# New step lists for a chunked delta-rule stage, its first dense blocks moved into the last round, and weight rows reordered in DRAM

### Which function is being tuned?

```python
# 1. delta-rule attention: batch 4, heads 8, seq 768, head_dim 48
for t in range(S):
    kt, vt, bt = k_n[:, :, t], v[:, :, t], beta[:, :, t, None]
    y[:, :, t] = einsum('bhd,bhde->bhe', q[:, :, t], state)
    v_old = einsum('bhde,bhd->bhe', state, kt)
    state = state + bt[:, :, :, None] * einsum('bhd,bhe->bhde', kt, vt - v_old)
# 2. dense block on x = y as [3072, 384]
h = x @ w_in                                   # 384 -> 2048
g = h * tanh(log1p(exp(minimum(h, 20))))
x = g @ w_out                                  # 2048 -> 384
# 3. eight experts, every token through all of them, weights P from 8 Sinkhorn rounds
P = sinkhorn(x @ w_gate)
for e in range(8):
    out += P[:, e:e+1] * (maximum(x @ w1[e], 0) @ w2[e])
```

### Which lines change?

The one round list and the tail become three lists: `ATTENTION_HEAD` (first round), `ATTENTION_ROUND` (rounds 1 to 10) and `ATTENTION_LAST` (last round). Each PSUM bank now stands with its step behind a colon. The order of the steps is a new one on every engine; some small products that use a part of the array stand side by side (`B4.1 B4.3 B4.0`), and steps move between rounds. On the last round, the up products of the first two dense blocks (h0, h1) are cut into three parts each, placed among the merges, and written to banks of the attention stage; two instead of three weight pieces are split within attention. The masks are loaded over ScalarE's queue. The rows of w_in are brought into the stage's row order by transfers from DRAM to DRAM, two for each of the early k loads; the dense block then loads a whole piece with one transfer.

```diff
+ATTENTION_HEAD = {
+    "PE": (
+        "F1.1@0:2 F1.2@0:0 F1.0@0:3 F2.1@0:12 F2.2@0:30 F2.0@0:12 F1.3@0:0 F2.3@0:03 H.0@0 H.2@0 H.1@0 X0.2@0 "
...
+    "POOL": (
+        "sq@0 bk@0 "),
 ATTENTION_ROUND = {
     "PE": (
...
-        "T1.1 X1.2 Z1.0 T1.3 Q.1@-1 Z1.1 X2.0 T1.2 B4.2@-1 Z1.3 B4.3@-1 X2.1 Z1.2 T2.0 W.1@-1 X2.2 X2.3 Z2.0 "
-        "B4.1@-1 T2.1 T2.2 T2.3 X3.0 Z2.1 B1.3 Z2.2 T3.0 Z2.3 X3.1 F1.1@+1 F1.0@+1 X3.2 Z3.0 X3.3 T3.1 F1.3@+1 "
...
+        "B4.2@-1:1 T1.0 T1.2 Z0.3 X2.1 W.0@-1 T2.1 Z1.0 X1.3 Z1.2 W.1@-1 T1.3 Z2.1 X2.0 X2.2 B4.1@-1:0 B4.3@-1:3 "
+        "B4.0@-1:1 T2.0 Z1.3 X3.1 T2.2 B1.1:0 Z2.0 B1.2:2 X2.3 Z2.2 T3.1 F1.2@+1:0 T2.3 X3.0 X3.2 Z3.1 F1.1@+1:2 "
...
     "POOL": (
-        "ZZ.2 sq@+2 RT.3 bk@+1 RT.2 RT.1 kn@+1 RT.0 bv@+1 NT.1@+1 ZZ.1@+1 NT.0@+1 ZZ.0@+1 NT.3@+1 NT.2@+1 "
-        "ZZ.3@+1 "),
+        "sq RT.1@-2 kn@-1 RT.3@-2 RT.2@-2 bv@-1 NT.2@-1 NT.1@-1 NT.0@-1 ZZ.2@-1 ZZ.0@-1 ZZ.1@-1 bk NT.3@-1 "
+        "ZZ.3@-1 RT.0@-1 "),
...
-    "PE": {('B2', 2, 11): [(0, 'h')], 'end': [(1, 'h')]},
+ATTENTION_LAST = {
+    "PE": (
...
+        "Z2.1@11 W.0@10 X3.2@11 T3.0@11 X2.3@11 h0.0@11:3 T3.2@11 T2.3@11 h0.1@11 Z2.3@11 Z3.0@11 X3.1@11 "
+        "Z3.2@11 X3.3@11 h0.2@11 T3.3@11 X4.2@11 T3.1@11 X4.0@11 Z3.3@11 T4.2@11 B1.1@11:1 Z3.1@11 X4.3@11 "
...
+        "B1.0@11:1 T5.2@11 T5.3@11 X5.0@11 X5.1@11 Z5.3@11 Z5.2@11 T5.0@11 h1.0@11:0 res.3@11 T5.1@11 h1.1@11 "
+        "Z5.1@11 Z5.0@11 res.2@11 h1.2@11 corr.3@11 corr.2@11 res.1@11 res.0@11 B2.2@11:2 corr.1@11 B2.3@11:3 "
+        "corr.0@11 Q.1@11:1 W.1@11 B2.1@11:2 B2.0@11:3 Q.0@11:1 W.0@11 "),
...
+    def placed(engine):
+        yield from attention_order(ATTENTION_HEAD[engine])
+        for r in range(1, NW - 1):
+            for kind, g, ahead, banks in attention_order(ATTENTION_ROUND[engine]):
+                if 0 <= r + ahead < NW:
+                    yield kind, g, r + ahead, banks
+        yield from attention_order(ATTENTION_LAST[engine])
...
-        sp.dma_start(mask[:], masks).then_inc(masks_in, 16)
...
                 load_k(sp, n)
+                for i in (2 * (n - W), 2 * (n - W) + 1):
+                    if i < runs:
+                        move_rows(sp, i)
...
+        act.dma_start(mask[:], masks).then_inc(masks_in, 16)
...
+    def move_rows(sp, i):
+        m, at, source, row, size = RUNS[i]
+        to, rows = [x.rearrange("p (f m c) -> p f m c", f=FC, m=MC) for x in (w_rows[at:at + size], w_in[row:row + size])]
+        sp.dma_start(to[:, :, m], rows[:, :, source]).then_inc(rows_moved, 16)
...
     def sp_program(sp):
+        sp.wait_ge(rows_moved, 16 * len(RUNS))
         for read in attention.inputs_read:
             sp.wait_ge(*read)
         for n, (t, i) in enumerate(pieces):
             if n >= 2:
                 sp.wait_ge(wlo_ready, n - 1)
-            if t == 1:
-                sp.dma_start(stage[n % 2][:], w_out[:, i * PIECE * CH:(i + 1) * PIECE * CH]).then_inc(staged[n % 2], 16)
-                continue
-            for m, at, source, row, size in RUNS:
-                sp.dma_start(stage[n % 2][at:at + size, :].rearrange("p (f m c) -> p f m c", f=PIECE, m=MC)[:, :, m],
-                             w_in[row:row + size, :].rearrange("p (f m c) -> p f m c", f=FC, m=MC)[
-                                 :, i * PIECE:(i + 1) * PIECE, source]).then_inc(staged[n % 2], 16)
+            sp.dma_start(stage[n % 2][:], (w_rows, w_out)[t][:, i * PIECE * CH:(i + 1) * PIECE * CH]).then_inc(staged[n % 2], 16)
...
+        def up(tb, f, m):
+            at = bass.ds(tb * TB, TB)
+            return three(nc, h_of(tb, f)[:], [w[:, f, m, :] for w in w1],
+                         [x[:, m, at] for x in (x_hi, x_lo)], start=(m == 0), stop=(m == MC - 1))
+
+        def first_up(f, m):
+            if m == 0:
+                pe.wait_ge(wlo_ready, pieces.index((0, f // PIECE)) + 1)
+            last = up(0, f, m)
+            if m == MC - 1:
+                last.then_inc(h_done, 1)
```

More of the change, by code:

```diff
@@ L29 @@
 MERGES = [2, 4, 8, 16, 32, 64]
+ATTENTION_HEAD = {
[8 rows of a table added]
+    "ACT": (
[6 rows of a table added]
+    "DVE": (
[5 rows of a table added]
+    "POOL": (
+        "sq@0 bk@0 "),
+    "SP": (
+        "loadk@2 "),
+}
 ATTENTION_ROUND = {
     "PE": (
[7 rows of a table removed]
-    "ACT": (
[5 rows of a table removed]
[7 rows of a table added]
+    "ACT": (
[5 rows of a table added]
     "DVE": (
[4 rows of a table removed]
[4 rows of a table added]
     "POOL": (
-        "ZZ.2 sq@+2 RT.3 bk@+1 RT.2 RT.1 kn@+1 RT.0 bv@+1 NT.1@+1 ZZ.1@+1 NT.0@+1 ZZ.0@+1 NT.3@+1 NT.2@+1 "
-        "ZZ.3@+1 "),
+        "sq RT.1@-2 kn@-1 RT.3@-2 RT.2@-2 bv@-1 NT.2@-1 NT.1@-1 NT.0@-1 ZZ.2@-1 ZZ.0@-1 ZZ.1@-1 bk NT.3@-1 "
+        "ZZ.3@-1 RT.0@-1 "),
     "SP": (
-        "q loadv@+1 loadk@+2 "),
+        "q loadv loadk@+2 "),
 }
[L56 to L61, removed]
-    "PE": {('B2', 2, 11): [(0, 'h')], 'end': [(1, 'h')]},
-    "ACT": {('eZ3', 0, 11): [(-3, '')], ('eT3', 2, 11): [(-2, '')], ('eT5', 1, 11): [(-1, '')], ('xhi', 0, 11): [(0, 'g')], 'end': [(1, 'g')]},
-    "DVE": {('eX4', 2, 11): [(-2, 'split')], ('eX5', 1, 11): [(-1, 'split')], ('xlo', 0, 11): [(0, 'g')], 'end': [(1, 'g')]},
+ATTENTION_LAST = {
[12 rows of a table added]
+    "ACT": (
[8 rows of a table added]
+    "DVE": (
[7 rows of a table added]
+    "POOL": (
+        "sq@11 RT.3@9 RT.2@9 kn@10 NT.2@10 RT.1@9 NT.1@10 ZZ.1@10 NT.0@10 ZZ.0@10 ZZ.2@10 bv@10 NT.3@10 ZZ.3@10 "
+        "bk@11 RT.3@10 RT.2@10 kn@11 RT.1@10 NT.2@11 NT.1@11 RT.0@10 NT.0@11 ZZ.0@11 ZZ.1@11 ZZ.2@11 RT.2@11 "
+        "NT.3@11 ZZ.3@11 RT.1@11 bv@11 RT.0@11 RT.3@11 "),
+    "SP": (
+        "loadv@11 q@11 "),
 }
@@ L88, in mm @@
     return nc.tensor.matmul(out, lhsT, rhs, start=start, stop=stop)
-Attention = namedtuple("Attention", "sp pool act dve pe inputs_read k_read x_split")
+Attention = namedtuple("Attention", "sp pool act dve pe inputs_read k_read x_split first_h hn_ready second_g")
+BEGUN = 2
+DENSE_STEPS = {"table", "split", "g", "h0", "h1"}
 def attention_order(words):
@@ L97, in attention_order @@
     for word in words.split():
-        step, _, wave = word.partition("@")
+        step, _, banks = word.partition(":")
+        step, _, wave = step.partition("@")
         kind, _, g = step.partition(".")
-        out.append((kind, int(g or 0), int(wave or 0)))
+        out.append((kind, int(g or 0), int(wave or 0), [int(b) for b in banks]))
     return out
@@ L160, in attention_programs @@
     ident, nupper_upper, z2mask = mask[:, 0, :], mask[:, 1:3, :], mask[:, 3, :]
-    def steps(engine):
[L164 to L170, removed]
+    def placed(engine):
[5 more added lines that the diff above has]
+        yield from attention_order(ATTENTION_LAST[engine])
+    def steps(engine):
+        return [(kind, g, n) for kind, g, n, _ in placed(engine)]
     M_USES = ["T2"] + [(kind, i) for i in range(NM) for kind in "XTZ"] + ["res", "corr"]
@@ L186, in last_chunk, with o_bank @@
         return n >= NW - W
-    O_BANKS = {(word.split(".")[0], int(word[-1])): tuple(int(b) for b in banks) for word, banks in ATTENTION_BANKS.items()}
-    o_uses = [[] for _ in range(4)]
+    O_BANKS = {(kind, g, n): banks for kind, g, n, banks in placed("PE") if banks}
+    o_uses, h_uses, after_h = [[] for _ in range(4)], {}, {}
     for kind, g, n in steps("PE"):
-        if (kind, g) in O_BANKS and not (kind == "B1" and first_chunk(n)) and not (kind == "B4" and last_chunk(n)):
-            for i in O_BANKS[kind, g]:
-                o_uses[i].append((kind, g, n))
-    def o_bank(kind, g, b=0):
-        return O_BANKS[kind, g][b]
+        if (kind, g, n) in O_BANKS and not (kind == "B1" and first_chunk(n)) and not (kind == "B4" and last_chunk(n)):
+            for i in O_BANKS[kind, g, n]:
+                if kind in DENSE_STEPS:
+                    h_uses[kind] = i, len(o_uses[i])
+                    continue
+                o_uses[i].append((kind, g, n))
+                before = [f for f in h_uses if h_uses[f] == (i, len(o_uses[i]) - 1)]
+                if before:
+                    after_h[kind, g, n, i] = int(before[0][1:]) + 1
+    z_on_vector = {(kind, g, n) for kind, g, n in steps("DVE") if kind[:2] == "eZ"}
+    def o_bank(kind, g, n, b=0):
+        return O_BANKS[kind, g, n][b]
     def o_count(kind, g, n, b=0):
-        return o_uses[o_bank(kind, g, b)].index((kind, g, n)) + 1
+        return o_uses[o_bank(kind, g, n, b)].index((kind, g, n)) + 1
     def filled(eng, kind, g, n, b=0):
-        eng.wait_ge(O_filled[o_bank(kind, g, b)], o_count(kind, g, n, b))
+        eng.wait_ge(O_filled[o_bank(kind, g, n, b)], o_count(kind, g, n, b))
     def drained(eng, kind, g, n, b=0):
-        eng.wait_ge(O_drained[o_bank(kind, g, b)], o_count(kind, g, n, b))
+        eng.wait_ge(O_drained[o_bank(kind, g, n, b)], o_count(kind, g, n, b))
     def bank_free(pe, kind, g, n, b=0):
+        i = o_bank(kind, g, n, b)
         if o_count(kind, g, n, b) > 1:
```

(106 more changed lines are left out.)

13 lines of the change are left out of this document (4 added, 9 removed), and 66 rows, old and new, of tables (ATTENTION_HEAD, ATTENTION_LAST, ATTENTION_ROUND).

### What does the profiler show before the change?

One profiled execution on the slowest core, in us unless ns is written; L12 is line 12 of the kernel. 1 busy time (PEld: TensorE's weight loads), 2 busy tenths in 40 slices (PEclk: granted clock), 3 DMA queues, 4 the chain that ended last, 5 costly groups with the idle time before them and its releaser, 6 DMA issues.

```text
span 2402.7 us, 38815 instructions
## 1 busy us (share of the span) xinstructions
PE 2355.3 (98%) x15984; PEld 1971.2 (82%) x15984; DVE 1263.2 (53%) x2309; ACT 850.4 (35%) x1900; POOL 422.1 (18%) x344
## 2 busy tenths in 40 slices
PE   6999998799999999999999999999999999999999
PEld 5889997688888788888888888888888888888887
DVE  6887876777777655433443443443343333333344
ACT  5888886566666511111111111111111111111111
POOL 7878873000000100000000000000000000000000
PEclk9999998999999999999999999999999999999999
DMA  3221211200000101011010110100101101011013
GB/s 77 47 47 47 47 27 36 72 1 0 0 0 14 41 7 46 10 49 44 14 44 9 53 40 13 49 35 23 44 9 49 44 14 44 9 53 40 18 33 68
DMA packets 101905, 79.15 MB, mean 33 GB/s; under 512 B 76896, under 2 KB 83808, under 8 KB 99808
## 3 DMA queue, kind: packets, MB, share of 16 engines
q1 hardware_dynamic: 101744, 76.84, 11.0%
HBM read 71.81 MB, written 5.01 MB: 32 GB/s over the span
## 4 chain that ended last, share of the span: by engine, by line
PE 93%; DVE 2%; SPq 1%; ACT 1%; POOL 1%; issue 1%; DMA 1%; DVEq 0%; ACTq 0%; POOLq 0%
PE ex_h L88 46%; PE ex_y L88 45%; SPq L709 1%; PE ex_logits L88 1%; PE ex_y L510 1%; DVE at_X L451 0%; DMA de_stage<-w_in 0%; ACT at_Z L369 0%; DVE de_w_lo L781 0%; PE ex_logits L510 0%; ACT de_w_hi L721 0%; DVE de_hg L809 0%; DVE de_en L796 0%; DVE at_Z L454 0%; ACT at_T L369 0%
## 5 line engine op out<-in xcount | busy, mean ns | idle before, releaser
L1230 DVE SCALAR_TENSOR_TENSOR ex_r_lo<-ex_h,ex_r_hi 128x512 fp32r<-128x512 f32 x384 | 264.5, 689 | 929.7 <-ACT ex_r_hi L1109 929.3
L1109 ACT ACTIVATE ex_r_hi<-ex_h 128x512 fp32r<-128x512 f32 x384 | 229.8, 599 | 1285.0 <-PE ex_h L88 1285.0
L88 PE MATMUL ex_h<-x_hi,ex_w_lo 128*128 128x512 f32 x1152 | 448.1, 389 | 0.0
L88 PE MATMUL ex_h<-x_lo,ex_w_hi 128*128 128x512 f32 x1152 | 448.1, 389 | 0.0
L88 PE MATMUL ex_y<-ex_r_hi,ex_w_lo 128*128 128x512 f32 x1152 | 448.1, 389 | 0.0
L88 PE MATMUL ex_y<-ex_r_hi,ex_w_hi 128*128 128x512 f32 x1152 | 448.1, 389 | 0.0
L88 PE MATMUL ex_y<-ex_r_lo,ex_w_hi 128*128 128x512 f32 x1152 | 448.1, 389 | 0.0
L88 PE MATMUL ex_h<-x_hi,ex_w_hi 128*128 128x512 f32 x1152 | 448.1, 389 | 0.0
L1059 POOL TENSOR_TENSOR ex_w_lo<-ex_stage,ex_w_hi 128x512 fp32r<-128x512 f32 x90 | 115.8, 1288 | 1702.7 <-ACT ex_w_hi L1091 1664.7
L88 PEld LDWEIGHTS ex_h<-x_hi,ex_w_hi 128*128 128x128 f32 x1152 | 216.2, 188 | 45.1 <-issue 0.2
L88 PEld LDWEIGHTS ex_h<-x_hi,ex_w_lo 128*128 128x128 f32 x1152 | 216.2, 188 | 45.0
(11 more groups left out here) (154 smaller groups left out, 3313.5 us busy)
## 6 DMA issues: line engine op xcount, KB each, us to landing
ex_stage<-w_exp SPq DMA_DIRECT2D x15, 1536.0 KB, 6.2
ex_pb<-p_rows SPq DMA_DIRECT2D x90, 256.0 KB, 3.3
at_qT<-q_t SPq DMA_DIRECT2D x12, 512.0 KB, 3.8
at_k_in<-k SPq DMA_DIRECT2D x12, 384.0 KB, 3.7
out<-ex_stage SPq DMA_DIRECT2D x60, 64.0 KB, 1.9
de_stage<-w_out SPq DMA_DIRECT2D x8, 384.0 KB, 3.2
at_v_in<-v SPq DMA_DIRECT2D x12, 192.0 KB, 3.2
de_stage<-w_in SPq DMA_DIRECT2D x56, 32.0 KB, 1.8
```

Of the source, the lines that this page charges most:

```text
L88: return nc.tensor.matmul(out, lhsT, rhs, start=start, stop=stop)
L1109: nc.scalar.activation(r[0][:, j, :], h_bank[j][:], ACT.Relu).then_inc(hi_ready, 1)
L1230: nc.vector.scalar_tensor_tensor(out=r[1][:, j, :], in0=h_bank[j][:], scalar=0.0, in1=r[0][:, j, :].bitcast(F32), op0=ALU.max, op1=ALU.sub ...
```

### How fast was the old version?

| what | value |
|---|---|
| time, median of 3 (lowest, highest) | 2405.25 us (2404.19 to 2407.14) |
| profiled execution, its time / its span | 2404.46 us / 2402.7 us |
| PE busy, share of the span | 2355.3 us, 98% |
| DVE / ACT / POOL busy | 1263.2 / 850.4 / 422.1 us |
| mean granted PE clock | 0.993 |
| chain that ended last, by engine | PE 93%, DVE 2%, SPq 1%, ACT 1%, POOL 1%, issue 1%, DMA 1% |
| PE busy in 0 to 10 / 10 to 20 / 30 to 40 us | 0.00 / 7.49 / 7.18 us, clock 1.00 / 1.00 / 0.89 |
| PE busy in 60 us slices from 60 to 360 us | 58.49, 59.44, 59.44, 59.55, 59.42 us |
| same chain step in two following rounds | at 168.00 us and 199.57 us |
| PE busy in 420 to 480 us | 47.81 us, clock 0.94 |
| DMA issues of w_in rows into the stage | x56 of 32 KB and smaller ones |

### Faster or slower?

New time over old: 0.9876, so faster.

The changed kernel takes 2375.74 us (2375.18 to 2376.18), against 2405.56 us for the kernel before in the runs on the same chip: 29.8 us less, ratio 0.9876, 95% interval 0.9864 to 0.9888. The profiled execution has a span of 2374.0 us against 2402.7 us, and a mean clock of 0.997 against 0.993.

What follows compares the result with a forecast made beforehand. Almost all of the span was taken as PE work left alone, the change acting on the first 480 us. Savings of 12 + 2 + 5 + 3 + 2 = 24 us gave 2381 us, range 2370 to 2392 us (8 in 10).

Steps and rivals of the forecast that it cites:

- Start of the dense block: One transfer per w_in piece cuts the pitch from 10.9 to about 8.3 to 8.8 us: 12 us, plus 2 us clock.
- Last round: Between 380 and 400 us, h0 and h1 products fill 4.8 us of PE idle at low clock: 5 us gained.
- Middle rounds: Ten PE-bound attention rounds of 31.6 us: products side by side may save 0.1 to 0.3 us each, 2 us in all.
- First round: PE waits behind GpSimd's NT and ZZ steps; serving three groups first and earlier second-wave kn gain 3 us.
- The way to the other side: Middle rounds 3 us longer from eviction waits, or DRAM moves delaying k loads: about 2412 us; slower by over 0.2%: 0.02.

### Why was the prediction right, and which terms were mis-sized?

The forecast was 24 us less, 2381 us; the measured time is 2375.7 us, 29.8 us less, inside the range of 2370 to 2392 us. The largest term was right. That the sum came as near as it did is in part luck: the term of the first round was too high by 6.4 us (3 us gained, 3.4 us lost), and that of the middle rounds too low by about 5 us.

The main cause of the gain is the loading of w_in: 17 small transfers per weight piece, issued one by one, held back the start of the dense block, and one transfer per piece takes that away. With the rows moved in DRAM and everything else as before, the kernel took 2389.3 us, 15.8 us less than 2405.1 us. With the small transfers put back into the changed kernel it took 2402.1 us, 26.3 us more than 2375.7 us.

- *Start of the dense block, 12 us plus 2 us for the clock.* Right in mechanism and nearly in size: 15.8 us by the row moves alone. (Five pieces at the forecast's own pitches of 8.3 to 8.8 us give 10.5 to 13 us, not 11 to 13.) The issuing took 7.8 us per piece and stood in the chain of waits with 46.9% of 417 to 490 us; after, that chain is PE alone. What the forecast did not see is the coupling: the new last list splits weights amid the merges, on ScalarE, and that order pays only if the pieces are there. With late pieces ScalarE sat idle for 4.46 us in the last round, PE waited 4.4 us for an eviction behind it, the clock then stood at 0.50 from 372 to 384 us, and attention ended 8.9 us later (415.0 instead of 406.1 us).
- *Last round, 5 us by h0 and h1 in the holes.* Right, as far as the two products go: with them back behind the merges the kernel took 2380.7 us, 5.0 us more. Not foreseen: even so, the stretch from wave 9's correction to the end of attention was 69.4 us against 72.9 us before, so the new order of the other steps there saves about 3.5 us besides. In the changed kernel PE is busy for 39.45 us from 380 to 420 us at full clock, against 33.95 us at 0.83 before.
- *Middle rounds, 0.1 to 0.3 us each, 2 us in all.* This is the term of the sum that was most mis-sized. A round fell from 31.58 to 30.72 us, 0.86 us. Setting only the three B4 products of a round apart again, each with a full-array product between, made the round 31.54 us and the kernel 7.3 us slower (2383.0 us). The forecast took PE's 99% busy for a sign that only little could be saved; but a change between full-array and part-array products costs time that counts as busy (with the three apart PE was busy for 59.0 of 60 us from 180 to 240 us, and for 59.4 in the changed kernel, whose round is 0.8 us shorter). The price stood in the starts of the trace before, where four full-array matmuls took 0.11 us ahead of full ones and 0.22 us ahead of a part-array one (128*64 is the part of the array in use):

```profile
221.70 0.28 PE L88 MATMUL ex_h<-at_T,at_NT 128*128 128x64 f16 x4
221.81 0.28 PE L88 MATMUL ex_h<-at_X,at_Z 128*128 128x64 f16 x4
222.03 0.44 PE L88 MATMUL ex_y<-at_U,at_kn 128*64 128x48 f32 x8
```

About 0.6 us of the 0.8 us a round is read from such starts; some 0.2 us is longer waiting, mainly for VectorE's at_gram. The Trainium skill, page "TensorEngine Tiling (Array Packing)", section "Key Properties", says that changing the tiling mode drains TensorE. By that rule the trace agrees, with 0.10 us on the way in and 0.38 us less for the three B4 when they stand together.
- *First round, 3 us gained by serving three groups first.* Wrong in sign: wave 0's correction ended 4.3 us later (61.5 against 57.2 us). The forecast looked at GpSimd's NT and ZZ steps and not at the transfers and the list ahead of the first transpose. With masks, identity copy and the second wave's squares put back to their old places the kernel took 2372.3 us, 3.4 us less than the changed one, and that correction ended at 57.9 us: the loss was gone, but of the 3 us of gain still nothing showed. The trace names two parts, whose shares no run separates: the mask transfer, begun at once on ScalarE's queue, delays the first k, which released GpSimd at 6.05 instead of 3.77 us; and the second wave's squares, 1.4 us, stand between bk and kn of the first wave. The Trainium skill, page "DMA: Bandwidth & Descriptors", section "Issuing engines are not separate DMA queues", says that transfers started by ScalarE, SyncE or GpSimd end on the same 16 DMA engines and interleave. By that rule the trace agrees: with the masks back behind the other loads, k released GpSimd at 4.11 us. But that alone made the kernel 1.4 us slower, as VectorE then waited 3.94 us for the masks ahead of the norms.
- *The way to the other side, rounds 3 us longer through new waits or DRAM moves that delay the k loads.* It did not come. New waits of PE exist in the rounds (4.7 us in all from 60 to 330 us against 0.8 us before, 2.0 us of it for VectorE's at_gram), but they are small. With the row moves and the old lists attention ended 0.7 us later, and a round kept its 31.58 us.

By the traces the gain divides as: head +4.3 us, waves 0 to 9 -6.5 us, from there to the end of attention -5.1 us, first 512 dense tokens -21.1 us, all the rest -0.3 us. Of the 13.6 us by which the changed kernel beats the one with only the rows moved, the B4 order (7.3 us), the h products (5.0 us) and the loss in the head (3.4 us) leave about 4.7 us (13.6 - 7.3 - 5.0 + 3.4). By the traces the order of the last round's other steps is about 3.5 us of it; no run put that order back alone, and the rest stays open.

### What carries over to other kernels?

Count the transfers per piece where a stage starts from staged data: each takes its time on the issuing queue (0.46 us here), and a layout change done earlier, in time nobody waits for, turns many into one. On a TensorE that shows 99% busy, compare the distances between starts, not the busy times: here products on part of the array cost a change in and out, and placing them side by side paid it once. When a step of the next stage is put into an in-order list among steps of the current one, its data must be there, or it holds up both; and a transfer moved to another queue can still delay the one that the chain waits for (by 1.9 us here).

### What did the runs show that had not been expected?

- Three part-array products apart instead of together cost 0.8 us of a 30.7 us round, of which the busy share of PE shows little (59.0 against 59.4 of 60 us).
- The same loading change is worth 15.8 us with the old lists and 26.3 us with the new ones.
- A mask transfer of 640 KB begun beside the first k load of 384 KB delays the step behind k by 1.9 us: it starts at 6.05 us, and at 4.11 us with the masks back behind v.
- In the last round before, the granted clock was 1.00 from 380 to 387 us, with PE busy for 5.26 of the 7 us, and then 0.51 from 387 to 401 us (levels 2.4 and 1.2 GHz). In the changed kernel PE was busy for 6.66 us in the first of these stretches, and the clock stayed at 1.00.
